# Second layer's lower weight parts on another engine, and three pieces of work at the seams of the stages in another place

### What does this kernel compute?

```python
def _attn_ref(q, k, v, a_re, a_im):          # B, H, S, D = 4, 8, 768, 48
    mag = np.sqrt(a_re * a_re + a_im * a_im)
    scale = np.minimum(mag, 0.999) / (mag + 1e-06)
    a_re_n, a_im_n = (a_re * scale, a_im * scale)
    for t in range(S):
        new_re = ar * S_re - ai * S_im
        new_im = ar * S_im + ai * S_re
        S_re, S_im = (new_re + kv, new_im)    # kv = outer(k[t], v[t])
        y[:, :, t] = np.einsum('bhd,bhde->bhe', q[:, :, t], S_re)

def _moe_ref(x, w_gate, w_val, w_out, rms_g):   # 3072 tokens, 384 wide, 1536 hidden
    xn = x / np.sqrt(np.mean(x * x, axis=-1, keepdims=True) + 1e-06) * rms_g
    g = xn @ w_gate
    silu = g * (1.0 / (1.0 + np.exp(-g)))
    return silu * (xn @ w_val) @ w_out

def _moe2_ref(x, w_in, w_out):                  # 2048 hidden
    h = x @ w_in
    g = np.maximum(h, 0.0) + np.log1p(np.exp(-np.abs(h)))
    return g @ w_out
```

### What was edited?

On GpSimd (`pool`) the function `w2_lo_of` and its calls are gone, and `lo2` of the very last block. On VectorE (`dve`) `w2_lo_of` is called behind the products of the last tile of the first layer, its last call behind the first softplus. On ScalarE (`act`) the last `w2_hi_of` stands behind `exp_of(0, 0)`, and in the step that has a unit to transpose but no attention work (T = 4, i = 3) `xh_of` stands ahead of `hi`. On TensorE that unit's transposition stands ahead of `out_block`, and the one-column product of the check stands behind `tile2(0)`. The last lower part is made by VectorE, the copy of the third bank by ScalarE.

```diff
@@ sync, at the end
             for m in range(NJ):
-                if m == 0:
-                    sp.wait_ge(end_act, 1)
+                if m != 1:
+                    sp.wait_ge(end_act, 1 + m // 2)
                 else:
-                    sp.wait_ge(end_dve, m)
+                    sp.wait_ge(end_dve, 1)
@@ gpsimd
-            def w2_lo_of(slot):
-                q0 = sum(len(x) for x in W2_PLAN[:slot])
-                for i, (kind, f) in enumerate(W2_PLAN[slot]):
-                    at_ = w2_slot(kind, f)
-                    pool.wait_ge(w2_hi, q0 + i + 1)
-                    pool.tensor_tensor(slab[:, at_ + 1, :], stage2[:, i, :], slab[:, at_, :].bitcast(F32),
-                                       ALU.subtract).then_inc(w2_lo, 1)
...
-            def tile(T, last=False):
-                for i in range(UT):
-                    if last and i:
-                        w2_lo_of(3 * i - 1)
-                    lo(T, 3 * i)
-                    if last:
-                        w2_lo_of(3 * i)
-                    lo(T, 3 * i + 1)
-                    if last:
-                        w2_lo_of(3 * i + 1)
-                    lo(T, 3 * i + 2)
-                if last:
-                    w2_lo_of(F1 - 1)
...
             for T in range(NT):
-                tile(T, last=T == NT - 1)
+                for f in range(F1):
+                    lo(T, f)
...
-            with pool.Fori(0, NT) as T:
+            with pool.Fori(0, NT - 1) as T:
                 for f in range(F2):
                     lo2(T, f)
+            for f in range(F2 - 1):
+                lo2(NT - 1, f)
@@ scalar, step
                 if m is not None:
                     kt_copy(m, 1)
+                elif x is not None:
+                    xh_of(x, par, col, T)
                 if T is not None:
                     hi(T, 3 * i + 2)
                 if last:
                     w2_hi_of(3 * i + 1)
-                if x is not None:
+                if m is not None and x is not None:
                     xh_of(x, par, col, T)
@@ scalar, tile
-                if last:
-                    w2_hi_of(F1 - 1)
@@ scalar, tile2
                     exp_of(T, f)
+                    if first and f == 0:
+                        w2_hi_of(F1 - 1)
@@ scalar, at the end
+            act.wait_ge(last_bank, NJ)
+            act.activation(ytile[:, 2, :], ybank[2][:, :], ACT.Copy).then_inc(end_act, 1)
@@ vector, step (w2_lo_of as it was on gpsimd)
                     p_of(T, 3 * i)
+                if final and i:
+                    w2_lo_of(3 * i - 1)
...
                     p_of(T, 3 * i + 1)
+                if final:
+                    w2_lo_of(3 * i)
...
                     p_of(T, 3 * i + 2)
+                if final:
+                    w2_lo_of(3 * i + 1)
@@ vector, tile2
                     sp_of(T, f)
+                    if first and f == 0:
+                        w2_lo_of(F1 - 1)
@@ vector, at the end
+            dve.wait_ge(hi2_done, F2 * NT)
+            dve.tensor_tensor(pl[:, (F2 - 1) % 2, :], hid[:, (F2 - 1) % 2, :], ph[:, (F2 - 1) % 2, :].bitcast(F32),
+                              ALU.subtract).then_inc(last_low, 1)
...
-            dve.wait_ge(last_bank, NJ)
-            dve.tensor_copy(ytile[:, 2, :], ybank[2][:, :]).then_inc(end_dve, 1)
@@ tensor, step
+                if m is None and x is not None:
+                    xt_of(x, m)
                 if T is not None:
                     out_block(T, 3 * i + 2)
-                if x is not None:
+                if m is not None and x is not None:
                     xt_of(x, m)
@@ tensor, out2
-                pe.wait_ge(lo2_done, F2 * T + f + 1)
+                if by_bank:
+                    pe.wait_ge(last_low, 1)
+                else:
+                    pe.wait_ge(lo2_done, F2 * T + f + 1)
@@ tensor
+            tile2(0, 0, first=True)
             pe.wait_ge(plain_min, 5)
             pe.matmul(sbank[0:1, 0:1], okmin[:, :], one[:, :], start=True, stop=True).then_inc(plain_sum, 1)
-            tile2(0, 0, first=True)
```

More of the change, by code:

```diff
@@ L239, in program @@
         o_act, o_dve, o_stored = sem("o_act"), sem("o_dve"), sem("o_stored")
-        last_bank, end_act, end_dve = sem("last_bank"), sem("end_act"), sem("end_dve")
+        last_low, last_bank, end_act, end_dve = sem("last_low"), sem("last_bank"), sem("end_act"), sem("end_dve")
         plain_min, plain_sum, plain_known = sem("plain_min"), sem("plain_sum"), sem("plain_known")
@@ L1149, in y_out, with w2_lo_of, step @@
                 dve.tensor_copy(ytile[:, 2, :], ybank[2][:, :]).then_inc(y_dve, 1)
-            def step(n, m, x, par=0, col=0, T=None, i=0):
+            def w2_lo_of(slot):
+                q0 = sum(len(x) for x in W2_PLAN[:slot])
+                for i, (kind, f) in enumerate(W2_PLAN[slot]):
+                    at_ = w2_slot(kind, f)
+                    dve.wait_ge(w2_hi, q0 + i + 1)
+                    dve.tensor_tensor(slab[:, at_ + 1, :], stage2[:, i, :], slab[:, at_, :].bitcast(F32),
+                                      ALU.subtract).then_inc(w2_lo, 1)
+            def step(n, m, x, par=0, col=0, T=None, i=0, final=False):
                 if not T + i:
@@ L1343, in tile @@
                     step(*(u if not isinstance(u, int) or u < NU else None for u in (n, m, x)),
-                         par=1 - par, col=i, T=T, i=i)
+                         par=1 - par, col=i, T=T, i=i, final=last)
                     if last and i == 2:
```

### What does the profiler show before the change?

The page is one execution under the profiler, slowest core; times in us unless marked ns, Lnnn a source line. Parts: engine busy times, 40 slices in busy tenths (PEclk is TensorE's granted clock), DMA queues, the critical chain, the costliest instruction groups (busy, mean ns, idle before and its releaser), DMA issues.

```text
span 1144.2 us, 16983 instructions
## 1 busy us (share of the span) xinstructions
PE 1065.6 (93%) x5474; PEld 910.4 (80%) x5474; DVE 650.9 (57%) x2170; ACT 723.9 (63%) x1327; POOL 251.7 (22%) x259
## 2 busy tenths in 40 slices
PE   0577789999999999999999999989999999999997
PEld 0577778888888888888888877878888888888886
DVE  6999888888888988888886110221222213122211
ACT  5687656667666656666674434476666666676664
POOL 2122100010000101000100125633333333333332
PEclk9999989999999999999999999999999999999999
DMA  5888743444533533454444137510101001010000
GB/s 133 193 196 191 163 97 90 94 112 104 133 90 91 127 90 91 98 137 94 110 95 118 33 64 188 132 60 1 56 1 36 20 1 55 0 55 0 28 1 29
DMA packets 54322, 97.37 MB, mean 85 GB/s; under 512 B 9057, under 2 KB 30433, under 8 KB 54241
## 3 DMA queue, kind: packets, MB, share of 16 engines
q1 hardware_dynamic: 33504, 63.34, 18.5%
q0 software_dynamic: 15552, 25.96, 14.0%
q10 hardware_dynamic: 5184, 7.08, 2.2%
HBM read 49.02 MB, written 9.50 MB: 51 GB/s over the span
## 4 chain that ended last, share of the span: by engine, by line
PE 51%; issue 25%; POOL 11%; DVE 9%; ACT 2%; DMA 1%; POOLq 0%; SPq 0%; DVEq 0%; ACTq 0%
PE gbank L1492 25%; PE ybank L1492 12%; POOL pl L534 10%; DVE prep L892 4%; PE xbank L1521 3%; PE sbank L1509 3%; PE xbank L1520 3%; PE xbank L1524 2%; PE xbank L1500 1%; DVE pk L892 1%; DVE prep L926 1%; DMA pl<-hid 1%; PE sbank L1532 1%; ACT prep L575 1%; DMA a_in<-in_a 1%
## 5 line engine op out<-in xcount | busy, mean ns | idle before, releaser
L1492 PE MATMUL gbank<-xh,slab 128*128 128x512 f32 x1296 | 406.5, 395 | 2.5 <-ACT xh L619 1.5
L1492 PE MATMUL ybank<-ph,slab 128*128 128x512 f32 x1008 | 314.6, 393 | 5.5 <-ACT ytile L667 2.6
L1492 PEld LDWEIGHTS gbank<-xh,slab 128*128 128x128 f32 x1296 | 242.2, 190 | 51.5 <-ACT xh L619 1.7
L1492 PE MATMUL gbank<-xl,slab 128*128 128x512 f32 x648 | 254.1, 392 | 0.0
L1492 PEld LDWEIGHTS ybank<-ph,slab 128*128 128x128 f32 x1008 | 186.2, 188 | 43.7 <-issue 7.1
L1492 PE MATMUL ybank<-pl,slab 128*128 128x512 f32 x504 | 196.3, 389 | 0.0
L534 POOL TENSOR_TENSOR pl<-hid,ph 128x512 fp32r<-128x512 f32 x96 | 125.7, 1309 | 265.6 <-ACT ph L827 265.6
L1366 DVE SCALAR_TENSOR_TENSOR hid<-gbank,hid 128x512 f32<-128x512 f32 x72 | 49.8, 692 | 213.2 <-ACT hid L818 213.2
L511 POOL DMA_DIRECT2D pl<-hid x72 | 61.3, 852 | 484.1 <-ACT pl L660 476.2
L1492 PEld LDWEIGHTS gbank<-xl,slab 128*128 128x128 f32 x648 | 122.5, 189 | 26.4
L1492 PEld LDWEIGHTS ybank<-pl,slab 128*128 128x128 f32 x504 | 94.6, 188 | 20.1
(11 more groups left out here) (154 smaller groups left out, 1575.4 us busy)
## 6 DMA issues: line engine op xcount, KB each, us to landing
pl<-hid POOLq DMA_DIRECT2D x72, 256.0 KB, 3.7
mm<-pk SPq DMA_DIRECT2D x96, 144.6 KB, 3.2
a_in<-in_a SPq DMA_DIRECT2D x24, 384.0 KB, 3.7
kq_in<-in_kq SPq DMA_DIRECT2D x24, 384.0 KB, 3.4
ytile<-in_w ACTq DMA_DIRECT2D x36, 192.0 KB, 4.1
slab<-in_w POOLq DMA_DIRECT2D x36, 192.0 KB, 5.4
prep<-in_w SPq DMA_DIRECT2D x32, 192.0 KB, 2.6
v_in<-in_v SPq DMA_DIRECT2D x24, 192.0 KB, 3.5
```

Of the source, the lines that this page charges most:

```text
L1492: last = pe.matmul(out, slab[:, slot + part, cols], x, start=f, stop=l)
```

### What were the times without the change?

| | |
|---|---|
| time, median of 3 | 1146.66 us |
| profiled execution | 1146.07 us, its span 1144.2 us |
| granted TensorE clock | 0.995 of full speed |
| TensorE busy | 1065.6 us, 93% |
| VectorE busy | 650.9 us, 57% |
| ScalarE busy | 723.9 us, 63% |
| GpSimd busy | 251.7 us, 22% |

### Did it help?

The edit saved 0.66% of the run time.

| | before | after |
|---|---|---|
| time, median | 1146.32 us (4 runs) | 1138.87 us (4 runs, 1137.80 to 1139.61) |
| ratio | | 0.9934, 95% interval 0.9917 to 0.9951 |
| profiled execution, its span | 1146.07 us, 1144.2 us | 1139.61 us, 1137.9 us |

The account below looks back on a forecast made before the run. TensorE was taken to bound the kernel wherever the change acts, so gains come only from its waits: 1.5 + 1.9 + 2.6 + 0.3 + 0.6 + 0.1 = 7.0 us, 1146.7 to 1139.7, stated as 1140.0; range 1138.6 to 1142.8.

Parts of the forecast that it names:

- 2.6 off: Seam: with the last weights' rounding behind the first softplus, TensorE's 2.6 us wait for the copy of ybank goes.
- Lower parts by VectorE: Last tile, first layer: without GpSimd's subtractions ahead, transfers into pl start earlier; 1.9 of 2.1 us of TensorE waits go.
- Earlier transposition: Last tile's first product: its 1.5 us wait for the copy of xh should all go, ScalarE being idle before it.
- The check's product: Check's one-column product moved to a later place: its 0.3 us wait goes, though not the product.
- The end: Kernel's end: last low part on VectorE takes 0.6 off the 0.9 us wait, last copy on idle ScalarE 0.1 more.
- The other side: VectorE, waiting for ScalarE's rounding, holds back products in some ten of twelve blocks, 1 us each: near 1149.7; slower 0.02.

### Why was the prediction right, and which terms were off?

The prediction was 1140.0 us with a range of 1138.6 to 1142.8, by a sum of 7.0 us of stops taken away; the measured change was 7.5 us (1146.32 to 1138.87 us), near the lower end of the range. The mechanism was right: TensorE's products fill the span where the change acts, their busy time stayed (1065.6 and 1066.3 us), and the gain came out of its stops. By the starts of the same products in the traces before and after, the stretches that the change touches are 7.66 us shorter. Terms of the sum had a wrong size: one was too large by 0.1 us, the others too small by up to 0.3, and the price of a fall of the clock was missing.

**The main cause** is at the seam between the two layers (from the second layer's first hidden block to its fourth). There ScalarE rounded the last weights, and waited for their loads, ahead of the table load and the first softplus, and the copy that frees `ybank` came late. TensorE stood 2.6 us, and behind such a stop it may run at half clock. With only that rounding moved behind the first softplus in the kernel before, the time fell by 3.4 of the 7.5 us (1145.18 to 1141.77, ratio 0.9965, interval 0.9952 to 0.9977); with only it put back in the changed kernel it rose from 1138.87 to 1142.12 us and the wait was there again at 2.40 us, although VectorE made the lower parts. The order in ScalarE's list was the cause, not the speed of the subtractions.

**Step that was mis-sized: "2.6 off" for this wait.** The step priced the stop by its own length. From one product's start to the next it cost 2.72 us more than the usual 0.23, and the first products behind it 0.13 us, so 2.85 us in the trace from which the prediction was made. In three of four traces with the stop the granted clock of TensorE fell behind it to 0.50, its lower level of 1.2 GHz (0.52 to 0.55 as the mean of 3.3 to 3.7 us); with the rounding alone put back, nine products took 3.71 us in place of 2.16. In such an execution the fall costs another 1.3 to 1.6 us, and the stop 4.2 to 4.5 us in all. The trace before had none of it (the products behind the stop at clock 1.00), a second execution of the same kernel had it. The recorded runs of the kernel before split alike: beside the runs with the rounding alone moved (1141.77 us), those with a mean clock of 0.995 took 2.8 us more and those with 0.993 took 4.5 us more. The trace before did have a warning elsewhere: at 161.43 us TensorE had stood 2.37 us, and the clock was 0.50 from 162 to 168 us. The Trainium skill, "TensorE: Matmul & The Clock Gate", section "Why this matters for your kernels", warns that idle gaps between bursts of matmuls lower TensorE's throughput, and it speaks of longer gaps than these. Here the drop came behind stops of 2.40, 2.56 and 2.58 us as well, and the measurement decides.

**Lower parts by VectorE, 1.9 us predicted.** The idea was that GpSimd's subtractions stand in front of its transfers, and that TensorE waits for two of them in the last tile. One of the two waits, of 0.63 us, is at the seam. With the subtractions alone put back on GpSimd, the kernel took 1141.13 us, 2.3 above the changed one by the medians, which is not much more than the scatter of the runs; its trace shows the cause: the transfer at the seam began 1.1 us after its data was ready, when two subtractions of 1.0 us were through, and 0.3 us after it in the changed kernel. Between the kernels before and after, the two starts behind these waits moved from 1.81 and 1.02 us after the product ahead to 0.57 and 0.50, so 1.76 us went. The wait in the tile left 0.2 us over, since a transfer there still took 7.5 us from its issue to its landing (7.3 before). The number was near; what it left out is that the second wait isn't a fixed 0.6 us. In a second execution of the kernel before it was 1.17 us, and 1.5 us in the kernel that kept the subtractions on GpSimd and had the check's product moved away: whatever brings TensorE to it earlier goes into it. The subtraction of 128 x 384 takes 0.50 us on VectorE (three in 1.50) and 0.98 on GpSimd (three in 2.96). The Trainium skill, "GPSIMD Engine Reference", section "4.1 Engine selection", gives elementwise work with two inputs to VectorE and calls GpSimd about twice as slow; the trace agrees.

**Earlier transposition, 1.5 us predicted.** Right in size: the stop of 1.47 us went, and 1.60 us with it between the last output block and the next tile's first product. One premise was read wrong: ScalarE wasn't idle just before that copy (`xh`). It was making a high part (`hi`, from 660.43 us) when the transposition ended at 660.66 us, and the copy began at 660.97; so the copy had to go ahead of `hi` too, as the change did. Put back alone, the trace has 1.47 and 1.60 again; the times, 1139.64 against 1138.87 us, are too near to measure it.

**The check's product, 0.3 us predicted.** Too small in these traces: only the wait was counted. TensorE went from one block to the next in 1.04 us (737.16 to 738.20) where 0.23 is normal, a cost of 0.81; in its new place, where its operand is long there, 0.44 us (801.24 to 801.68), a cost of 0.21. So 0.6 us. In the second execution of the kernel before, the check's product waited for nothing and cost 0.21 us there too, and the transfer behind it cost 0.5 us more. The two terms are one: 2.2 us predicted, 2.4 measured.

**The end, 0.7 us predicted.** Right: the last wait fell from 0.86 to 0.24 us, and 0.14 us went behind the last block.

**Left out: the start after a stop.** The first nine products after a stop took 2.16 us in place of 2.04, with the clock at 1.00. This holds behind short stops too, so only the two that went whole count, the one for `xh` and the one for the copy: 0.24 us (an estimate from these rows). With it the terms give 1.60 + 1.76 + 2.72 + 0.60 + 0.62 + 0.14 + 0.24 = 7.68 us, against the 7.66 us of the stretches.

**The other side** was that VectorE, waiting in order for ScalarE's rounding, would hold back products. It didn't: in the last tile TensorE has one wait left, 0.2 us, for a transfer. VectorE was busy 15 us of the 90 from 650 to 740 us before the change and 30 after, which found room.

### What carries over to other kernels?

When one engine's products fill the span, list its stops and find for each what stands ahead of the releasing instruction in its own engine's list; work that isn't needed yet and may wait for a transfer belongs behind work that is. Price a stop at its length plus the restart, and where it is as long as those of 2.4 to 2.6 us here look at more than one execution for a half-clock stretch behind it. Parts that free the same engine in series are to be made together: what one gains at an earlier point, the next wait takes back until its own cause is gone.

### What did the runs show of the hardware that wasn't expected?

At the seam a stop of TensorE of 2.4 to 2.6 us, in dense work at full clock, was followed by 3.3 to 3.7 us at about half clock in three of four executions; the stops of 1.2 to 1.6 us in the last tile, ahead of it and at the seam were followed by none in any trace. Two executions of one and the same kernel differ in it; the block of nine behind the stop took 3.49 us in one and 2.16 in the other, about as much as the difference between their times.

A longer fall stands in every one of the eight traces at another place, in the first tile, where TensorE waits 2.4 us for VectorE's mask. The kernel before, eight products at full clock, the wait and then the stretch behind it:

```profile
157.98 1.08 PE L1509 MATMUL sbank<-mm 96*128 96x128 f32 x8
161.43 0.88 PE L1532 MATMUL sbank<-ident,xn 128*128 128x128 f32 x3 [2.37 <-DVE at L1097]
```

```profile
162.00:168.00 6.00, 6.00 (x29) 5.79 (x28) 5.57 (x14) 1.84 (x4) 0.84 (x1) 0.50 0.27 47
```

TensorE is busy without a gap from 161.43 to 171.07 us, with every product at about half pace: those of 128x512 start 0.43 us apart in place of 0.23, and the attention's small ones 0.21 in place of 0.11. So the change left a stop of the same kind in place, with a fall that costs up to 4.5 us (an estimate: half-pace work of 9.6 us). No run here moved this stop, so what sets off the fall there isn't shown.

The clock's column is to be read with care at the start of the kernel. From 60 to 133 us it prints 0.55 in the trace with the lower parts back on GpSimd and 1.00 in the one with the rounding back:

```profile
60.00:133.00 73.00, 51.70 (x265) 50.23 (x265) 69.92 (x282) 57.24 (x143) 17.94 (x22) 0.55 0.83 195
```

```profile
60.00:133.00 73.00, 53.99 (x265) 52.32 (x265) 69.91 (x282) 57.32 (x142) 17.98 (x22) 1.00 0.84 195
```

But the products have the same pace in both. Eight of the same kind as above, first with the lower parts back, then with the rounding back:

```profile
100.73 1.97 PE L1647 MATMUL sbank<-mm 96*128 96x128 f32 x8
```

```profile
100.67 1.97 PE L1646 MATMUL sbank<-mm 96*128 96x128 f32 x8
```

They take 1.97 us in both and 1.08 us from 157.98 us on in the kernel before. So TensorE ran at about half pace in this stage in both executions, whatever the column prints, and the mean clock of a whole run (0.995 before) doesn't count it. Whether that costs time in this stage isn't shown: no execution ran it at full pace.
